# 480 unused bytes in SBUF ahead of the attention rows: operands 32 bytes lower modulo 512

**Profiler page.** The page is one execution under the profiler, slowest core; times in us unless marked ns, Lnnn a source line. Parts: engine busy times, 40 slices in busy tenths (PEclk is TensorE's granted clock), DMA queues, the critical chain, the costliest instruction groups (busy, mean ns, idle before and its releaser), DMA issues.

```text
span 1184.6 us, 15983 instructions
## 1 busy us (share of the span) xinstructions
PE 1180.8 (100%) x5737; PEld 997.3 (84%) x5737; DVE 808.5 (68%) x1242; ACT 556.3 (47%) x984; POOL 103.5 (9%) x147
## 2 busy tenths in 40 slices
PE   9999999999999999999999999999999999999999
PEld 7888888888888888888888988888888888888888
DVE  6888878686786967769544555784678468654562
ACT  6886656555555655556444432262226223521232
POOL 0001112121221202111000000000000000000000
PEclk9999999999999999999999999999999999999999
DMA  8798754534454435443220448546845774665454
GB/s 292 246 386 293 260 202 135 195 111 136 147 176 141 142 117 176 151 142 133 85 76 9 170 178 301 214 171 250 308 165 207 259 293 160 220 233 196 160 207 166
DMA packets 66787, 225.26 MB, mean 190 GB/s; under 512 B 7200, under 2 KB 10784, under 8 KB 58528
## 3 DMA queue, kind: packets, MB, share of 16 engines
q1 hardware_dynamic: 51568, 171.46, 41.1%
q0 software_dynamic: 15152, 52.96, 12.8%
HBM read 162.53 MB, written 61.87 MB: 189 GB/s over the span
## 4 chain that ended last, share of the span: by engine, by line
PE 100%; DVE 0%; issue 0%
PE ps_y L850 55%; PE ps_h L850 28%; PE ps_t L850 13%; PE ps_y L914 1%; PE ps_t L876 1%; PE ps_y L929 0%; PE ps_h L914 0%; PE ps_t L914 0%; PE ps_y L894 0%; PE ps_y L968 0%; DVE stT L1854 0%; DVE v_hi L1496 0%
## 5 line engine op out<-in xcount | busy, mean ns | idle before, releaser
L850 PE MATMUL ps_y<-v_hi,X_hi 128*128 128x512 f32 (+1 forms) x572 | 216.7, 379 | 0.0
L850 PE MATMUL ps_y<-v_hi,X_lo 128*128 128x512 f32 (+1 forms) x572 | 215.9, 377 | 0.0
L850 PE MATMUL ps_y<-v_lo,X_hi 128*128 128x512 f32 (+1 forms) x572 | 215.9, 377 | 0.0
L1499 DVE TENSOR_TENSOR t<-t 128x512 f32<-128x512 f32 (+1 forms) x144 | 94.9, 659 | 96.9 <-ACT t L1296 96.4
L1296 ACT ACTIVATE t<-ps_h 128x512 f32<-128x512 f32 (+1 forms) x144 | 82.5, 573 | 149.6 <-PE ps_h L850 147.8
L1195 ACT CAST v_hi<-t 128x512 fp32r<-128x512 f32 (+1 forms) x144 | 86.1, 598 | 117.5 <-DVE t L1499 113.2
L850 PE MATMUL ps_y<-X_hi,s_odd 128*128 128x512 f32 x448 | 140.8, 390 | 0.0
L1499 DVE TENSOR_TENSOR v_lo<-t,v_hi 128x512 fp32r<-128x512 f32 (+1 forms) x144 | 95.5, 663 | 52.5 <-ACT v_hi L1195 40.7
L850 PEld LDWEIGHTS ps_y<-v_hi,X_lo 128*128 128x128 f32 x572 | 107.5, 188 | 19.8
L850 PEld LDWEIGHTS ps_y<-v_lo,X_hi 128*128 128x128 f32 x572 | 107.5, 188 | 19.3
L850 PEld LDWEIGHTS ps_y<-v_hi,X_hi 128*128 128x128 f32 x572 | 107.5, 188 | 19.2
(11 more groups left out here) (286 smaller groups left out, 2324.9 us busy)
## 6 DMA issues: line engine op xcount, KB each, us to landing
top<-s_scratch SPq DMA_DIRECT2D x16, 1792.0 KB, 7.2
s_odd<-s_scratch SPq DMA_DIRECT2D x16, 1792.0 KB, 7.3
GA<-w_scratch SPq DMA_DIRECT2D x19, 1024.0 KB, 5.3
raw<-g_scratch SPq DMA_DIRECT2D x64, 256.0 KB
GB<-w_scratch SPq DMA_DIRECT2D x9, 1024.0 KB, 5.3
raw<-in_x_T SPq DMA_DIRECT2D x32, 256.0 KB
raw<-in_moe_w_in SPq DMA_DIRECT2D x32, 256.0 KB
raw<-in_x_tok SPq DMA_DIRECT2D x32, 256.0 KB
```

The lines of the kernel that those rows point to most:

```text
L850: mm = nc.tensor.matmul(dst, w, m, start=first and n == 0, stop=last and n == 2, skip_group_check=onto)
L1499: return nc.vector.tensor_tensor(dst, a, b, op)
```

**Timings so far.**

- time, median of 3: 1186.87 us (1186.47 to 1187.18)
- span of the profiled execution: 1184.6 us
- its busy share: TensorE, weight load, DVE, ACT, POOL: 100%, 84%, 68%, 47%, 9%
- granted TensorE clock: 1.00 in every stretch of 50 us
- matmuls: 5737

**Task.**

```python
def _attn_ref(x, state):                 # x (8, 8, 512, 64), state (8, 8, 32, 64)
    scores = scale * np.matmul(x, state.transpose(0, 1, 3, 2))
    ...
    xread = np.matmul(a, state)
    scores2 = scale * np.matmul(state, x.transpose(0, 1, 3, 2))
    ...
    sread = np.matmul(a2, x)
    return np.concatenate([xread, sread], axis=2)
def _moe_ref(x, w_in, w_out):            # x (4608, 512), w_in (512, 2048)
    h = np.maximum(x @ w_in, 0.0)
    return h * h @ w_out
def _moe2_ref(x, w1, w2, w3, w_out):     # w1, w2 (512, 1024), w3 (1024, 1024)
    a = x @ w1
    b = x @ w2
    h = a * b @ w3
    return h @ w_out
```

**Modification.** A tensor `gap` of 480 bytes per partition that nobody reads or writes is allocated between `X_lo` and `aT_hi`. Everything allocated after it lies 480 bytes higher, which is 32 bytes lower modulo 512 (residue 96 for 128, 288 for 320, 416 for 448). The constant offsets of the overlapping tensors move by the same 480 bytes. `ident`, `raw`, `X_hi`, `X_lo` and what overlaps them stay where they are.

```diff
     WARM = 9
+    GAP = 480
     RAW_AT = 4736
-    TOP_AT = 214144
+    TOP_AT = 214144 + GAP
     X_AT = 21120
     X_LO_AT = 53888
-    E_AT = 148608
-    E_LATE_AT = 177280
-    AT_AT = 86656
-    BD_AT = 139904
-    GA_AT = 181376
+    E_AT = 148608 + GAP
+    E_LATE_AT = 177280 + GAP
+    AT_AT = 86656 + GAP
+    BD_AT = 139904 + GAP
+    GA_AT = 181376 + GAP
     SHIFT = 320
-    GB_AT = 197760
-    ST_AT = 135808
-    V_AT = 111232
+    GB_AT = 197760 + GAP
+    ST_AT = 135808 + GAP
+    V_AT = 111232 + GAP
...
         X_hi = sb("X_hi", [P, KF, C], F32R)
         X_lo = sb("X_lo", [P, KF, C], F32R)
+        gap = sb("gap", [P, GAP // 4])
         aT_hi = sb("aT_hi", [P, 2, HG, S], F32R)
         aT_lo = sb("aT_lo", [P, 2, HG, S], F32R)
```

**After the run.** The edit cost 1.6% of the run time.

| | before | after |
|---|---|---|
| time, median of 4 | 1187.03 us (1186.47 to 1188.71) | 1206.12 us (1205.81 to 1206.47) |
| span of the profiled execution | 1184.6 us | 1204.2 us |

The kernel became slower by the factor 1.0159, 95% interval 1.0144 to 1.0173: 19.1 us, outside the forecast range. The profiled execution after took 1205.81 us.

What follows compares the result with a forecast made beforehand. The prediction took TensorE's matmul pace as the bound. Between a 9 us saving (1178 us), no change, and 2.4 to 4.8 us lost (1189 to 1192 us), it forecast 1186.2 us, range 1178 to 1193.

Steps and rivals of the forecast that it cites:

- TensorE alone sets the time: Whole kernel: TensorE busy in every slice, chain of waits 100% TensorE; DVE, ACT and transfers have slack.
- the pairs of X with something moved: About 3070 of some 4800 512-column matmuls: 1536 with v moving, 1344 with X moving, 192 at the start.
- a surplus over the columns: Steady-state matmul steps: 227 ns against 213 at 512 columns, 117 against 107 at 256; 14 and 11 ns on top.
- The 3 ns: 512-column pairs with X: if equal residues make the 3 ns, breaking them gives 3070 x 3 ns = 9 us, 1178 us.
- a fixed part of the length: Rival for 512-column matmuls: the 3 ns surplus comes with the length, nothing moves, sum 0; within 0.2% had 0.37.
- The route to slower: All 5737 matmuls: starts at 96, no multiple of 64 bytes, might cost 0.4 to 0.8 ns each, 2.4 to 4.8 us.
- the 0.27 on slower: Whole kernel: chance given to a time slower by over 0.2%; strongest route to it gave 1189 to 1192 us.

**Why the prediction was wrong.**

The main cause: 3072 matmuls of 512 columns have one operand in X and the other behind it, and the strip made their starts differ by 32 bytes modulo 512, where they had been equal. Their steps became about 6 ns longer on average: 227.5 to 233.3 ns for `v` moving over the weights in X, 226.9 to 233.3 ns for X moving over `top` or `s_odd`, and 3 ns for the 192 with 64 rows. That is 9.07 + 8.61 + 0.58 = 18.3 us; neighbours of such matmuls added 1.98 us, and the shorter ones gave 0.66 us back. The sum, 19.6 us, is the growth of the span from 1184.6 to 1204.2 us. With X lowered by the same 32 bytes, so that all differences are as before, the kernel took 1187.11 us against 1186.83 us for the kernel before.

Point by point:

- That TensorE alone sets the time, and that only the pace of its matmuls can move it, was right. It waits 1.3 us in all after the change, and DVE and ACT, with new addresses too, are busy 2.0 and 0.5 us longer off the chain.
- That the pairs of X with something moved are the ones to look at, 1536 and 1344 and 192, was right. Those are the groups that changed.
- The step that failed is what a pair does once its two starts differ. The prediction saw a surplus over the columns of 14 ns at 512 columns (equal residues) and 11 ns at 256 columns (320 bytes apart), and took from it that unequal residues would either save 3 ns or do nothing: a sum of 0 to -9 us. The 3 ns are not the price of equal residues: with operands 256 bytes apart the 512-column matmul is at 226.9 to 227.4 ns as well. They are not a fixed part of the length either: at 256 columns, 320 bytes apart before and after the change, `st_r` over `top` (the state rows over weights of the second network) went from 118 to 113 ns from start to start in eleven steps that came after pairs that the strip had parted. The comparison could not show what a difference costs, since length and difference changed together in it. What such a pair of 512 columns does is cost 6 ns: +18 us.
- The route to slower, a start off the 64-byte grid, was given 0.4 to 0.8 ns for each of 5737 matmuls, up to 1192 us. It had the right direction from a wrong mechanism, and the 0.27 on slower rested on nothing better. With every operand off that grid the kernel took 1187.11 us, and with every operand on it, but 64 bytes apart, 1202.75 us. It was this term that set the upper end of the range, 1193, so the range was too short by 13 us: a route in which unequal starts cost, the reverse of the one in which they save, was missing.
- The load of the transfers, or a lower clock, is not it: `v` with `X` takes 232.9 ns where the DMA share is 0.15 and where it is 0.56 to 0.74, with DVE busy 24 or 41 of 50 us, and the granted clock is 1.00 (2.4 GHz) throughout.

What the six runs and the two kernels say together, as ns from start to start in a 512-column matmul (bytes modulo 512 of the moving operand's start against its weights' start):

| strip | v against X | step | X against top, s_odd | step | time |
|---|---|---|---|---|---|
| none | 0 | 227.5 | 0 | 226.9 | 1187.03 us |
| 480 bytes | -32 | 233.3 | +32 | 233.3 | 1206.12 us |
| 480, ahead of all | 0 | 227.6 | 0 | 226.9 | 1187.11 us |
| 448 bytes | -64 | 234.0 | +64 | 228.9 | 1202.75 us |
| 256 bytes | 256 | 227.4 | 256 | 226.9 | 1187.18 us |
| 128 bytes | +128 | 233.2 | -128 | 232.8 | 1207.43 us |
| 32 bytes | +32 | 233.7 | -32 | 233.4 | 1205.45 us |

And with the strip put behind `v` and `stage`, so that `v` with `X` and `X` with `s_odd` are level again and `aT` with `GA` is not, the long durations moved to `aT` with `GA` (390 to 395 ns) and `X` with `top`, and left `X` with `s_odd` (390 ns): 1206.91 us. It is the pair, not the tensor.

Why a difference costs is not settled. The weight load of the next matmul begins 2 to 4 ns after nearly every matmul's start and lasts 187 or 188 ns, so it reads beside the moving rows. One idea is that the moving rows and the weights being loaded beside them hinder each other, and two places speak for it. In the run with the strip behind `v` and `stage`, the step is long (235.0 ns) at the last `v` with `X` of each row, where only the next matmul's weights lie 32 bytes off, and in the kernel after, it is long (235.3 ns) at the last `aT` with `G`, where likewise only the next weights are off. The opposite case, own weights off and the next ones level, gives no one answer: the last `v` with `X` before `aT` with `G` takes 226.6 ns with the 32-byte strip but 232.6 ns in the kernel after. So this is not shown. What went before counts as well. After mixed pairs, those that the strip parts, the steps of level ones, with both starts at one residue, stay long for one or two matmuls in the kernel after, for seven with the strip behind `v` and `stage`, and for all six of `aT` with `G` (229.1 to 235.4 ns) with the strip of 448 bytes, while matmuls of 256 columns behind mixed pairs, their own difference unchanged, were faster, 113 ns and not 118. No run set the next weights apart from a matmul's own all along.

The Trainium skill, "TensorE: Matmul & The Clock Gate", section "Step-by-step: what each phase is for", states that the moving operand and the weight load have separate read ports, and that loading does not take bandwidth from the running matmul. At differences of 0 and 256 bytes nothing here speaks against it, as the pace is 227 ns at both. At 32 and 128 bytes the pace of the same instructions is 233 ns, so the running matmul is not independent of where the weights lie, whichever part of the path ties the two.

**What to carry to other kernels.**

When TensorE has no waits, look at the step from one matmul's start to the next for each pair of operands, and at where the two operands start: here 512-column fp32r matmuls ran at 227 ns with starts equal or 256 bytes apart and at 233 ns with 32 or 128 bytes between them. In this kernel it paid to keep the stationary and moving operands of 512-column matmuls at one residue; a strip of 256 bytes between them was free here, and one of 480 cost 1.6%. A price for a layout change can't be read from two groups that differ in shape as well as in placement.

**What the runs showed of the hardware.**

- The pace of 512-column matmuls depends on the difference of the two SBUF start addresses, by 6 ns in 227, and not on the addresses themselves: with all starts 32 bytes lower, X over its weights took 226.9 ns, as before.
- Of the differences tried, 0 and 256 bytes were free. 32 (both ways) and 128 (both ways) cost about 6 ns. 64 cost 6.5 ns in `v` over X, moving rows below the weights, and 2.0 ns in X over `top` or `s_odd`, moving rows above.
- The effect outlives its pair. With the strip behind `v` and `stage`, seven level matmuls after mixed ones took 224.6 to 235.7 ns before the pace settled at 227. In the kernel after, eleven steps of 256 columns behind mixed pairs ran at 113 ns, where they had run at 118 with the same difference of their own starts; the same pair of operands was back at 118 ns 0.8 us later.
- Matmuls of 256 columns mind it less. `v` over X took 117.9 ns at 320 bytes apart in the kernel before, 116.8 ns at 288 in the kernel after and 119.4 ns at 256 with the 448-byte strip, in no run more than 0.4 us for the 192 of them. With what went before counting too, these are not prices of the differences alone.
